# Two-column thresholds for paired units in an attention, expert and MLP kernel

## The diff under test

The maxima and thresholds get 18 columns instead of 4, a column for each unit of two pairs, so that the columns of neighbouring units lie beside each other within a pair. The thresholds of units 0 and 1 of a pair become one operation of two columns, placed behind the second row maximum and ahead of the first mask; it stood as one operation ahead of the second maximum and one between the masks. The thresholds of units 3 and 4, which stood next to each other, become one operation of two columns in the same place.

```diff
-        neg_max = sb("neg_max", [P, 4])
-        thresh = sb("thresh", [P, 4])
+        neg_max = sb("neg_max", [P, 2 * UNITS])
+        thresh = sb("thresh", [P, 2 * UNITS])
...
+        def col_of(n, count=1):
+
+            return slice(n % (2 * UNITS), n % (2 * UNITS) + count)
...
-            def threshold(n):
-                b = n % 4
-                dve.wait_ge(nmax_ready, n + 1)
-                dve.tensor_scalar(thresh[:, b:b + 1], neg_max[:, b:b + 1], -1.0, minus_tau[:, 0:1], ALU.mult, ALU.add
-                                  ).then_inc(thr_ready, 1)
+            def threshold(n, count=1):
+                dve.wait_ge(nmax_ready, n + count)
+                dve.tensor_scalar(thresh[:, col_of(n, count)], neg_max[:, col_of(n, count)], -1.0, minus_tau[:, 0:1],
+                                  ALU.mult, ALU.add).then_inc(thr_ready, count)
...
                 row_max(n)
-                threshold(n)
                 row_max(n + 1)
+                threshold(n, 2)
                 mask(n)
-                threshold(n + 1)
                 mask(n + 1)
                 row_max(n + 2)
                 threshold(n + 2)
                 row_max(n + 3)
                 row_max(n + 4)
                 mask(n + 2)
-                threshold(n + 3)
-                threshold(n + 4)
+                threshold(n + 3, 2)
                 mask(n + 3)
                 mask(n + 4)
```

More of the change, by code:

```diff
@@ L1397, in row_max @@
                 dve.wait_ge(scores_ready, n + 1)
-                dve.tensor_reduce(neg_max[:, n % 4:n % 4 + 1], scores_of(n), AX.XY, ALU.max,
+                dve.tensor_reduce(neg_max[:, col_of(n)], scores_of(n), AX.XY, ALU.max,
                                   negate=True).then_inc(nmax_ready, 1)
-            def threshold(n):
-                b = n % 4
-                dve.wait_ge(nmax_ready, n + 1)
-                dve.tensor_scalar(thresh[:, b:b + 1], neg_max[:, b:b + 1], -1.0, minus_tau[:, 0:1], ALU.mult, ALU.add
-                                  ).then_inc(thr_ready, 1)
+            def threshold(n, count=1):
+                dve.wait_ge(nmax_ready, n + count)
+                dve.tensor_scalar(thresh[:, col_of(n, count)], neg_max[:, col_of(n, count)], -1.0, minus_tau[:, 0:1],
+                                  ALU.mult, ALU.add).then_inc(thr_ready, count)
             def mask(n):
                 p, w = divmod(n, UNITS)
-                b = n % 4
                 dve.wait_ge(exp_ready, n + 1)
                 dve.wait_ge(thr_ready, n + 1)
-                dve.scalar_tensor_tensor(out=by_halves(probs_of(n)), in0=scores_of(n), scalar=thresh[:, b:b + 1],
+                dve.scalar_tensor_tensor(out=by_halves(probs_of(n)), in0=scores_of(n), scalar=thresh[:, col_of(n)],
                                          in1=by_halves(probs_of(n)), op0=ALU.is_ge, op1=ALU.mult,
@@ L1797, in exponent @@
                 act.wait_ge(nmax_ready, n + 1)
-                act.activation(by_halves(probs_of(n)), scores_of(n), ACT.Exp, bias=neg_max[:, n % 4:n % 4 + 1]
+                act.activation(by_halves(probs_of(n)), scores_of(n), ACT.Exp, bias=neg_max[:, col_of(n)]
                                ).then_inc(exp_ready, 1)
```

## What the kernel has to compute

```python
scores = scale * np.matmul(q, k.transpose(0, 1, 3, 2))
thresh = np.max(scores, axis=-1, keepdims=True) - tau
scores = np.where(scores >= thresh, scores, -1000000000.0)
scores = scores - np.max(scores, axis=-1, keepdims=True)
attn = np.exp(scores)
attn = attn / (np.sum(attn, axis=-1, keepdims=True) + 1e-09)
return np.matmul(attn, v).astype(np.float32)
```

## Where the time went without the edit

| what | value |
|---|---|
| time, median of 3 (lowest to highest) | 1056.91 us (1056.76 to 1058.0) |
| the profiled execution: its own time | 1057.01 us |
| the profiled execution: span | 1055.2 us |
| TensorE (PE) matmul busy | 1030.5 us, 98% |
| VectorE (DVE) busy | 694.0 us, 66% |
| ScalarE (ACT) busy | 473.0 us, 45% |
| GpSimd (POOL) busy | 752.5 us, 71% |
| chain that ended last: PE / DVE | 91% / 2% |
| row maxima (DVE L1398) | 144 operations, mean 753 ns |
| masks (DVE L1412) | 144 operations, mean 812 ns |
| exponents (ACT L1798) | 144 operations, mean 739 ns |

### One profiled run, no edit

The page is one execution under the profiler, slowest core; times in us unless marked ns, Lnnn a source line. Parts: engine busy times, 40 slices in busy tenths (PEclk is TensorE's granted clock), DMA queues, the critical chain, the costliest instruction groups (busy, mean ns, idle before and its releaser), DMA issues.

```text
span 1055.2 us, 18567 instructions
## 1 busy us (share of the span) xinstructions
PE 1030.5 (98%) x5944; PEld 875.4 (83%) x5945; DVE 694.0 (66%) x1539; ACT 473.0 (45%) x951; POOL 752.5 (71%) x660
## 2 busy tenths in 40 slices
PE   7999999999998999999999999999999999999996
PEld 6777777777776888888888889999999999999995
DVE  7888888888884322222232247987877777778775
ACT  6877878778763222222222233433333333333332
POOL 5675756757627968876997406888778787787885
PEclk9999999999998999999999999999999999999999
DMA  5555655655525735544663520010100100000000
GB/s 134 129 132 147 173 140 146 179 147 129 151 91 176 279 122 206 190 140 159 225 224 138 199 60 21 2 30 21 40 1 31 30 16 19 28 31 1 11 21 30
DMA packets 98184, 109.44 MB, mean 104 GB/s; under 512 B 62592, under 2 KB 62592, under 8 KB 97600
## 3 DMA queue, kind: packets, MB, share of 16 engines
q1 hardware_dynamic: 86880, 85.40, 27.6%
q10 hardware_dynamic: 8112, 12.88, 3.7%
q0 software_dynamic: 3120, 10.24, 2.6%
HBM read 67.42 MB, written 27.32 MB: 90 GB/s over the span
## 4 chain that ended last, share of the span: by engine, by line
PE 91%; DVE 2%; POOL 2%; issue 2%; DMA 2%; ACT 1%; POOLq 0%; ACTq 0%; DVEq 0%
PE ps L1310 19%; PE ps L1325 18%; PE ps L1291 12%; PE ps L1257 11%; PE ps L1028 8%; PE ps L1092 8%; PE ps L1067 6%; PE ps L1134 2%; PE ps L1273 2%; PE ps L1003 2%; POOL x_sorted L911 2%; PE ps L1078 1%; PE ps L1244 1%; PE ps L1301 1%; DMA y_ranked<-y_sb 1%
## 5 line engine op out<-in xcount | busy, mean ns | idle before, releaser
L950 POOL TENSOR_SCALAR x_sb<-h_sq 128x384 f32<-128x384 f32 x96 | 147.8, 1539 | 8.1
L1291 PE MATMUL ps<-ring,hT 128*128 x600 | 143.3, 394 | 0.6 <-DVE hT L1657 0.5
L705 POOL TENSOR_TENSOR ring<-x_sb,ring 128x2048 fp32r<-128x2048 f32 x30 | 138.1, 4603 | 2.5
L1257 PE MATMUL ps<-ring,xT 128*128 x576 | 137.2, 393 | 0.1
L1291 PEld LDWEIGHTS ps<-ring,hT 128*128 128x128 f32 x600 | 110.8, 188 | 23.3 <-issue 1.1
L947 POOL TENSOR_SCALAR poly<-h_sq 128x384 f32<-128x384 f32 x96 | 57.4, 598 | 101.1 <-ACT h_sq L1980 94.0
L1257 PEld LDWEIGHTS ps<-ring,xT 128*128 128x128 f32 x576 | 106.3, 188 | 21.2 <-issue 0.3
L1398 DVE TENSOR_REDUCE neg_max<-ps 128x1 f32<-128x576 f32 x144 | 107.1, 753 | 25.5 <-PE ps L1028 24.5
L1412 DVE SCALAR_TENSOR_TENSOR probs<-ps,thresh,probs 128x576 f32<-128x576 f32 x144 | 115.7, 812 | 4.0 <-ACT probs L1798 0.6
L1028 PE MATMUL ps<-k_hl,q_dup 128*128 128x288 f32 (+1 forms) x640 | 116.1, 312 | 1.6 <-DVE probs L1412 1.6
L949 POOL TENSOR_TENSOR poly<-poly,h_sq 128x384 f32<-128x384 f32 x96 | 104.6, 1090 | 8.0
(11 more groups left out here) (233 smaller groups left out, 1806.6 us busy)
## 6 DMA issues: line engine op xcount, KB each, us to landing
x_sb<-in_moe_w_dram SPq DMA_DIRECT2D x26, 1024.0 KB, 5.8
q_dup<-q_dup SPq DMA_DIRECT2D x30, 288.0 KB, 3.1
y_ranked<-y_sb ACTq DMA_DIRECT2D x25, 256.5 KB, 3.4
x_sorted<-y_sb SPq DMA_DIRECT2D x12, 514.0 KB, 4.3
xs<-x_sorted ACTq DMA_DIRECT2D x22, 257.0 KB, 2.8
k_hl<-k_low SPq DMA_DIRECT2D x30, 160.0 KB, 2.5
v_in<-in_v_dram SPq DMA_DIRECT2D x32, 128.0 KB, 2.5
raw_early<-in_moe_w_dram SPq DMA_DIRECT2D x16, 256.0 KB, 3.3
```

What stands on the lines that cost most here:

```text
L705: pool.tensor_tensor(ring[:, low:low + CHUNK], raw, ring[:, high:high + CHUNK].bitcast(F32), ALU.subtract).then_inc(w_ready, 1)
L950: pool.tensor_scalar(is_large[:, b, :], h_sq[:, b, :], T_SQ, None, ALU.is_ge).then_inc(large_ready, 1)
L1257: mm = pe.matmul(psS[:, 0, n, :], rows_in[:, px, c * P:(c + 1) * P], ring[:, bass.ds(lo + (pw * SLOT + c * F + n * 512), 512)], start=(c = ...
L1291: mm = pe.matmul(place, hT[:, px, c * P:(c + 1) * P], ring[:, bass.ds(lo + (pw * SLOT + DC * F + c * DM), DM)], start=(c == 0 and px + pw ...
```

## On the chip

New time over old: 1.0119, so slower.

| | before | after |
|---|---|---|
| time, median (lowest to highest) | 1056.93 us (1056.76 to 1058.0) | 1069.47 us (1067.16 to 1072.31) |
| ratio, 95% interval | | 1.0119 [1.0106, 1.0132] |
| span of the profiled execution | 1055.2 us | 1070.5 us |

The change makes the kernel 12.5 us slower. Its profiled execution is the slowest of its four (1072.31 us), so it shows somewhat more of the loss than the median, 15.3 us of span.

What follows compares the result with a forecast made beforehand. The prediction took TensorE to bound the attention pairs. It added 0.25 us a pair over 15 pairs, 3.7 us, to 1056.9 for about 1060.6, and stated 1060.4 us, range 1057.2 to 1063.4.

Steps and rivals of the forecast that it cites:

- the later mask of unit 0: Attention pair: mask waits for the joint threshold behind the second maximum, starts 0.43 us late, delays TensorE's scores of unit 3.
- the price of the joint operation: Joint threshold of units 0 and 1: starts 0.79 us after the second maximum, mask 0.31 us after the threshold.
- TensorE set the pace of a pair: Attention, one steady head pair: TensorE busy 18.75 of 18.88 us, VectorE 16.13.
- saved VectorE time buys nothing: Attention: two threshold operations fewer in each of 16 pairs gain nothing; only a mask late enough to hold TensorE counts.
- the mask's term: Attention pairs after the first: late mask of unit 0 costs 0.25 us a pair, 3.7 us over 15 pairs.
- The way to the other side: Attention: if VectorE holds the pairs, 0.2 us a pair comes off, 3.2 us, giving 1053.7 us; chance of faster 0.08.

## Afterwards

### Why the prediction was wrong, and what of it was right

- The main cause, which the prediction lacked: a threshold of two columns (a joint one) was held up by a GpSimd operation that ran at the same time, and one of one column was not. Of the 32 joint thresholds in the profiled execution 13 took 1.28 to 1.35 us instead of 0.22, each until GpSimd's subtraction (1.28 to 1.41 us) had ended. By the lengths of the pairs they made about 10.0 us, and the later mask of unit 0 about 5.7, of the 15.3 us by which that execution's span grew. With the subtractions cut in halves and nothing else changed the held-up thresholds lasted 0.79 to 0.82 us, and the kernel took 1065.56 us in place of 1069.47. With the changed order kept and all thresholds split into single columns again, the longest took 215 ns and the kernel 1059.09 us; that took away the hold-ups and part of the mask's delay together.
- What the Trainium skill has on it: in "SBUF — State Buffer", section "Who interferes with whom", VectorE in a two-port mode and GpSimd use one pair of ports, and whichever comes second is blocked for the whole of the other's instruction; "VectorE: DVE Perf Modes", section "Mode 2×_2P — use both read ports for one tensor", lists a scalar operation from SBUF to SBUF whose outermost dimension above one is even as one that takes both ports. The traces agree with the first in that a held-up threshold lasts to the end of GpSimd's instruction (1.35 us beside 1.28, 0.80 beside a half of about 0.73), and with the second in that two columns wait and one does not. By the records of units 0 and 1, though, the held-up threshold is not the second to start: it starts up to 0.05 us ahead of GpSimd's operation. No counter here shows the ports or the mode itself.
- The failed step was the price of the joint operation. The forecast's sum gave it the price of a single one (0.31 us from its start to the mask behind it), and put nothing down for the joint threshold of units 3 and 4. With only that one joint and the rest as before, the kernel took 1061.15 us, 4.45 more than before, at 0.72 us for each of the five thresholds held up in its profiled execution. Rows that could have warned were in the timeline of before. The places of both joint operations lie beside GpSimd subtractions, and the single thresholds of units 1, 3 and 4 pass there unhurt (at most 216 ns in all 144):

```profile
219.95 1.29 POOL L730 TENSOR_TENSOR ring<-raw_early,ring 128x512 fp32r<-128x512 f32 x1
...
220.43 0.21 DVE L1404 TENSOR_SCALAR thresh<-neg_max,minus_tau 128x1 f32<-128x1 f32 x1
...
224.47 0.33 DVE L1404 TENSOR_SCALAR thresh<-neg_max,minus_tau 128x1 f32<-128x1 f32 x2
...
224.51 2.90 POOL L747 TENSOR_TENSOR q_dup<-q_raw,q_dup 64x576 fp32r<-64x576 f32 x2
```

The forecast took these times over for two columns, though nothing in them spoke for that shape. With units 0 and 1 alone joint, the single thresholds of units 3 and 4 lay wholly inside the subtraction in 13 of 16 pairs and took at most 217 ns, where six joint ones had taken 1.28 to 1.30 us.

- Right: that TensorE set the pace of a pair before (18.75 us busy of 18.88; it is busy as long after, in longer pairs), that saved VectorE time buys nothing, and that the later mask of unit 0 holds up TensorE's scores of unit 3. With only the thresholds of units 3 and 4 joint, a pair in which the joint one is not held up takes 18.84 to 18.87 us, no less than the 18.85 to 18.90 before. After the change TensorE's scores waited 13.4 us for masks in the attention, against 1.6 before.
- The size of the mask's term was too small: 0.25 us a pair was forecast, a pair with both joint thresholds quick (0.22 to 0.23 us) is 0.38 longer (19.26 against 18.88), 5.7 us over 15 pairs. The mask comes 0.53 us later, not 0.43: the joint threshold starts 0.86 us after the second maximum where 0.79 was taken, and the mask 0.34 after it where 0.31 was taken. This term alone would have given 1062.6 us, still inside the stated range, so what carried the time out of it is the hold-ups. Of the term the move behind the second maximum makes 0.16 us a pair, measured with single columns; the rest, about 0.22, comes from the joint operation, which must wait for the second maximum to be complete where a single one does not. (The forecast of 1060.4 also lies 0.2 us below its own sum, 1060.6, for no reason given.)
- The way to the other side (VectorE holding the pairs, 1053.7 us) had nothing behind it: in the steady pair before VectorE was busy 16.13 of 18.88 us, and the pairs with quick joint thresholds gain nothing from its shorter work.

### What to carry to other kernels

Joining two small operations changes more than their count: the joint one starts when the last of its inputs is complete, and its new shape may touch a resource that the old one left alone. Before widening a one-column VectorE operation between SBUF tensors, look at what GpSimd runs in that place of the timeline, and charge the joint operation with the longest of those. A mean of several times the minimum in a group of equal shapes (679 against about 220 ns) is the sign to look for two kinds of cases in it.

### What the runs showed of the hardware

- Where GpSimd's operation starts just behind a joint threshold, a near tie goes with the outcome. By the records the threshold starts less than 0.05 us ahead when it loses (129.39 and 129.44; 88.68 and 88.73), and more when it wins (230.47 and 230.53; 109.05 and 109.11). The four traces with joint thresholds hold 53 such cases: all 20 with a lead of at most 0.047 us lost, all 33 with 0.052 to 0.074 us won. A win hardly delays GpSimd: its ring subtraction takes 1.29 to 1.32 us then, 1.27 to 1.28 when the threshold waits. So one kernel has waits of 1.3 us in some pairs and not in others, and its times spread by 5.2 us (1067.16 to 1072.31), those with single columns by 1.0 us over ten executions. That the spread comes from a changing number of waits fits this, but only one execution of each kernel was traced.
- A GpSimd operation on 64 partitions (q_dup) held up a VectorE operation on 128 in full: 1.47 us, beside one of 1.40 that started 0.04 us later (112.33 and 112.37, with only units 3 and 4 joint).
- What a wait costs hangs on its place in the pair. At units 0 and 1 it was not given back by later work (1.11 us of a 1.35 us threshold is lost); at units 3 and 4 of the changed kernel a threshold of 1.29 us cost 0.37, and one of 0.82, with GpSimd's subtractions in halves, nothing.
